# The gates of the first two tiles by a hyperbolic tangent ahead of step 0, and the first x in two transfers

**Profile.** One profiled execution on the slowest core, in us unless ns is written; L12 is line 12 of the kernel. 1 busy time (PEld: TensorE's weight loads), 2 busy tenths in 40 slices (PEclk: granted clock), 3 DMA queues, 4 the chain that ended last, 5 costly groups with the idle time before them and its releaser, 6 DMA issues.

```text
span 1127.2 us, 12082 instructions
## 1 busy us (share of the span) xinstructions
PE 1061.3 (94%) x4608; PEld 875.0 (78%) x4608; DVE 978.2 (87%) x821; ACT 886.3 (79%) x894; POOL 241.8 (21%) x105
## 2 busy tenths in 40 slices
PE   3667899999999999999999999999999999999998
PEld 2555788788888888888888888888888888888776
DVE  5998999899999999899899989989989989878622
ACT  4766888878878888888888788888878887787654
POOL 1322432212122221212122121212222121221000
PEclk9887999999999999999999999999999999999999
DMA  9100001000001000001001000000000000000000
GB/s 322 46 11 27 1 9 30 17 10 28 19 10 28 19 10 29 1 19 38 1 19 37 1 19 20 19 19 19 19 19 19 19 19 1 1 19 1 1 19 19
DMA packets 16600, 27.83 MB, mean 25 GB/s; under 512 B 1184, under 2 KB 6048, under 8 KB 16544
## 3 DMA queue, kind: packets, MB, share of 16 engines
q1 hardware_dynamic: 15856, 25.80, 7.2%
q10 hardware_dynamic: 688, 1.28, 0.3%
HBM read 20.84 MB, written 6.23 MB: 24 GB/s over the span
## 4 chain that ended last, share of the span: by engine, by line
PE 69%; DVE 19%; issue 6%; ACT 5%; DMA 0%; DVEq 0%; ACTq 0%
PE h L198 35%; PE y L198 34%; DVE p_sb L426 3%; DVE lin_sb L423 3%; DVE p_sb L438 3%; DVE g_hi L434 3%; DVE q_sb L436 2%; DVE gate_sb L392 2%; DVE g_lo L440 2%; ACT q_sb L331 1%; ACT relu_sb L323 1%; ACT relu_sb L319 1%; DVE x_lo L416 1%; ACT lin_sb L329 0%; DVE hid_sb L398 0%
## 5 line engine op out<-in xcount | busy, mean ns | idle before, releaser
L511 POOL TENSOR_TENSOR g_lo<-relu_sb,g_hi 128x1024 fp32r<-128x1024 f32 (+1 forms) x85 | 203.4, 2393 | 716.2 <-ACT q_sb L331 696.8
L198 PE MATMUL y<-g_hi,wout_hi 128*128 128x512 f32 (+1 forms) x768 | 302.7, 394 | 33.1 <-DVE g_lo L440 25.6
L198 PE MATMUL h<-x_hi,win_hi 128*128 128x512 f32 (+1 forms) x768 | 302.6, 394 | 29.7 <-DVE x_lo L462 16.3
L198 PE MATMUL h<-x_lo,win_hi 128*128 128x512 f32 (+1 forms) x768 | 301.1, 392 | 0.0
L198 PE MATMUL h<-x_hi,win_lo 128*128 128x512 f32 (+1 forms) x768 | 300.9, 392 | 0.0
L198 PE MATMUL y<-g_lo,wout_hi 128*128 128x512 f32 (+1 forms) x768 | 300.1, 391 | 0.0
L198 PE MATMUL y<-g_hi,wout_lo 128*128 128x512 f32 (+1 forms) x768 | 299.9, 391 | 0.0
L319 ACT ACTIVATE relu_sb<-h 128x1024 f32<-128x1024 f32 (+1 forms) x96 | 97.9, 1019 | 162.3 <-PE h L198 150.2
L198 PEld LDWEIGHTS y<-g_hi,wout_hi 128*128 128x128 f32 x768 | 145.7, 190 | 71.3 <-issue 25.2
L198 PEld LDWEIGHTS h<-x_hi,win_hi 128*128 128x128 f32 x768 | 146.9, 191 | 61.9 <-issue 16.3
L423 DVE TENSOR_TENSOR lin_sb<-lin_sb,h 128x1024 f32<-128x1024 f32 (+1 forms) x96 | 115.8, 1206 | 78.7 <-ACT q_sb L331 78.7
(11 more groups left out here) (36 smaller groups left out, 933.6 us busy)
## 6 DMA issues: line engine op xcount, KB each, us to landing
gate_sb<-f_logit_dram SPq DMA_DIRECT2D x22, 256.0 KB, 2.7
hid_sb<-x_dram SPq DMA_DIRECT2D x11, 512.0 KB, 3.7
out_dram<-y_sb SPq DMA_DIRECT2D x10, 512.0 KB, 2.8
wout_raw<-moe_w_out_dram SPq DMA_DIRECT2D x8, 512.0 KB, 10.5
win_raw<-moe_w_in_dram SPq DMA_DIRECT2D x6, 512.0 KB, 9.6
win_raw<-moe_w_in_dram ACTq DMA_DIRECT2D x2, 512.0 KB, 6.9
out_dram<-y_sb SPq DMA_DIRECT2D x2, 256.0 KB, 2.0
hid_sb<-x_dram SPq DMA_DIRECT2D x1, 448.0 KB, 7.1
```

The source lines that it names most:

```text
L198: last = nc.tensor.matmul(dst, w[wi], m[mi], start=start and i == 0, stop=stop and i == 2)
L511: nc.gpsimd.tensor_tensor(lo, act2, hi.bitcast(F32), ALU.subtract).then_inc(g2lo_done, 1)
```

**Starting point.**

| what | value |
|---|---|
| time, median of 3 (lowest to highest) | 1129.07 us (1128.89 to 1130.97) |
| the profiled execution: its own time, its span | 1129.25 us, 1127.2 us |
| TensorE busy | 1061.3 us (94%) |
| VectorE busy | 978.2 us (87%) |
| ScalarE busy | 886.3 us (79%) |
| GpSimd busy | 241.8 us (21%) |
| first weight piece: rounding on ScalarE, remainder on GpSimd | 1.06 us, 2.35 us |
| moved by DMA from 0 to 60 us | 10.38 MB, mean 173 GB/s |

**Computes.**

```python
sig = 1.0 / (1.0 + np.exp(-f_logit))            # x, f_logit: 6080 tokens x 256, float32
f = lower_bound + (1.0 - lower_bound) * sig
for t in range(S):                              # S = 6080
    h = f[:, t] * h + (1 - f[:, t]) * x[:, t]   # a gated scan over the tokens
    y[:, t] = h
# layer 1, on x = y (d_ff = 2048)
h = x @ w_in                                    # 256 -> 2048
P = a[0] + a[1] * h + a[2] * h**2 + a[3] * h**3
Q = 1.0 + abs(b[0]) * abs(h) + abs(b[1]) * h**2
x = (P / (Q + 1e-06)) @ w_out                   # 2048 -> 256
# layer 2
r = np.maximum(x @ w_in2, 0.0)
out = (r * r) @ w_out2
```

**Change tried.** The gates of tiles 0 and 1 are made by sigmoid(z) = (1 + tanh(z / 2)) / 2: a Tanh pass and an affine pass, both on ScalarE, with no reciprocal. Tile 1's logits go to `y_sb`, which is free at that time, are loaded right behind the first weight piece, and their gate is made before step 0. ScalarE begins with another table set and loads the former one behind the rounding of x. The first x comes in two transfers, one from each of two queues, each ahead of a weight piece. Tiles from 2 on are as before.

```diff
--- before.py
+++ after.py
@@ -66,13 +66,16 @@
         gate_sb = sb("gate_sb", [P, KD, TOK])
         hid_sb = sb("hid_sb", [P, KD, TOK])
         y_sb = sb("y_sb", [P, KD, TOK])
-        coef = sb("coef", [P, 13])
+        coef = sb("coef", [P, 17])
         a_coef = [coef[:, i:i + 1] for i in range(4)]
         b0_abs, b1 = coef[:, 4:5], coef[:, 5:6]
         lb = coef[:, 6:8]
         lb_one = coef[:, 8:10]
         carry = coef[:, 10:12]
         q_one = coef[:, 12:13]
+        lb_mid, lb_half = coef[:, 13:15], coef[:, 15:17]
+
+        EARLY_GATES = 2
 
         h1 = ctx.enter_context(nc.psum_tensor("h1", [P, GC, TOK], F32))
         y1 = ctx.enter_context(nc.psum_tensor("y1", [P, KD, TOK], F32))
@@ -81,13 +84,15 @@
 
         coef_in, coef_ready = sem("coef_in"), sem("coef_ready")
         f_loaded, x_loaded = [sem(f"f_loaded{k}") for k in range(KD)], sem("x_loaded")
+        f1_loaded = [sem(f"f1_loaded{k}") for k in range(KD)]
+        x0_loaded = [sem(f"x0_loaded{k}") for k in range(KD)]
         w_loaded = [sem(f"w_loaded{i}") for i in range(4 * WQ)]
         w_hi, w_lo = sem("w_hi"), sem("w_lo")
         y_stored = sem("y_stored")
 
         up1_done, down1_done, up2_done, down2_done = (sem(k) for k in ("up1_done", "down1_done", "up2_done", "down2_done"))
 
-        gate_exp, gate_plus1, gate_recip, gate_ready = (sem(k) for k in ("gate_exp", "gate_plus1", "gate_recip", "gate_ready"))
+        gate_tanh, gate_exp, gate_plus1, gate_recip, gate_ready = (sem(k) for k in ("gate_tanh", "gate_exp", "gate_plus1", "gate_recip", "gate_ready"))
         gated, scanned, carried = sem("gated"), sem("scanned"), sem("carried")
         x1hi_ready, x1lo_ready = sem("x1hi_ready"), sem("x1lo_ready")
         x1hi_first = [sem(f"x1hi_first{k}") for k in range(KD)]
@@ -150,28 +155,35 @@
             src, (_, _, raw) = piece_of(c)
             eng.dma_start(raw, src).then_inc(w_loaded[c], 16)
 
+        def gate_of(t, k):
+
+            return (y_sb if t == 1 else gate_sb)[:, k, 0:width(t)]
+
         def gate_in(eng, t, k):
-            eng.dma_start(gate_sb[:, k, 0:width(t)], cols_of(t, f_cols)[:, k, :]).then_inc(f_loaded[k], 16)
+            eng.dma_start(gate_of(t, k), cols_of(t, f_cols)[:, k, :]).then_inc(f1_loaded[k] if t == 1 else f_loaded[k], 16)
+
+        def x0_in(eng, k):
+            eng.dma_start(hid_sb[:, k, 0:HEAD], cols_of(0, x_cols)[:, k, :]).then_inc(x0_loaded[k], 16)
 
         @block.sync
         def _(sp):
             def load_f(t, k):
-                need(sp, scanned, KD * (t - 1) + k + 1)
+                sp.wait_ge(scanned, KD * (t - 2 if t == 2 else t - 1) + k + 1)
                 gate_in(sp, t, k)
 
             def load_x(t):
-                need(sp, x1lo_ready, t)
-                if t:
-                    sp.wait_ge(carried, t + 1)
+                sp.wait_ge(x1lo_ready, t)
+                sp.wait_ge(carried, t + 1)
                 sp.dma_start(hid_sb[:, :, 0:width(t)], cols_of(t, x_cols)).then_inc(x_loaded, 16)
 
-            load_f(0, 0)
+            gate_in(sp, 0, 0)
             sp.dma_start(coef[:, 0:8], coefs).then_inc(coef_in, 16)
-            load_x(0)
+            x0_in(sp, 0)
+            load_piece(sp, 0)
+            for k in range(KD):
+                gate_in(sp, 1, k)
             for c in range(2, len(pieces) // 2):
                 load_piece(sp, c)
-            for k in range(KD):
-                load_f(1, k)
             load_x(1)
             for c in range(len(pieces) // 2, len(pieces)):
                 load_piece(sp, c)
@@ -181,10 +193,14 @@
                 if s == 3 and 0 <= t - 2 < TILES - 1:
                     sp.wait_ge(y_ready, t - 1)
                     sp.dma_start(cols_of(t - 2, out_cols), y_sb[:, :, 0:width(t - 2)]).then_inc(y_stored, 16)
-                if s == 6 and t + 2 < TILES:
+                if n == 0:
+                    for k in range(KD):
+                        load_f(2, k)
+                if s == 6 and 2 < t + 2 < TILES:
                     load_f(t + 2, 0)
                 if s == 7 and t + 2 < TILES:
-                    load_f(t + 2, 1)
+                    if t:
+                        load_f(t + 2, 1)
                     load_x(t + 2)
             for d in range(KD):
                 sp.wait_ge(y_last[d], 1)
@@ -269,21 +285,31 @@
 
         @block.scalar
         def _(act):
-            act.preload_act_table_set("natural_log_exp_and_others")
+            act.preload_act_table_set("exp_and_others")
             gate_in(act, 0, 1)
-            for c in range(2):
-                load_piece(act, c)
+            x0_in(act, 1)
+            load_piece(act, 1)
+
+            def tanh_gate(t, k):
+                act.wait_ge(f1_loaded[k] if t else f_loaded[k], 16)
+                g = gate_of(t, k)
+                act.activation(g, g, ACT.Tanh, scale=0.5).then_inc(gate_tanh, 1)
+
+            def affine_tanh(t, k):
+                act.wait_ge(gate_tanh, KD * t + k + 1)
+                g = gate_of(t, k)
+                act.activation(g, g, ACT.Identity, scale=lb_half[:, k:k + 1], bias=lb_mid[:, k:k + 1]).then_inc(gate_ready, 1)
 
             def exp_gate(t, k):
-                act.wait_ge(f_loaded[k], 16 * (t + 1))
-                g = gate_sb[:, k, 0:width(t)]
+                act.wait_ge(f_loaded[k], 16 * t)
+                g = gate_of(t, k)
                 act.activation(g, g, ACT.Exp, scale=-1.0).then_inc(gate_exp, 1)
-                act.wait_ge(gate_exp, KD * t + k + 1)
+                act.wait_ge(gate_exp, KD * (t - EARLY_GATES) + k + 1)
                 act.activation(g, g, ACT.Identity, bias=1.0).then_inc(gate_plus1, 1)
 
             def affine_gate(t, k):
-                act.wait_ge(gate_recip, 2 * (KD * t + k + 1))
-                g = gate_sb[:, k, 0:width(t)]
+                act.wait_ge(gate_recip, 2 * (KD * (t - EARLY_GATES) + k + 1))
+                g = gate_of(t, k)
                 act.activation(g, g, ACT.Identity, scale=lb_one[:, k:k + 1], bias=lb[:, k:k + 1]).then_inc(gate_ready, 1)
 
             def x1_round(t):
@@ -341,15 +367,20 @@
                 act.activation(r, r, ACT.Exp, scale=-1.0).then_inc(recip_done, 1)
 
             for k in range(KD):
-                exp_gate(0, k)
+                tanh_gate(0, k)
+            act.wait_ge(coef_ready, 1)
+            for k in range(KD):
+                affine_tanh(0, k)
             round_piece(0)
-            act.wait_ge(coef_ready, 1)
-            for k in range(KD):
-                affine_gate(0, k)
+            for k in range(KD):
+                tanh_gate(1, k)
             for k in range(KD):
                 act.wait_ge(scanned, k + 1)
                 act.activation(x1[0][:, k, 0:HEAD], hid_sb[:, k, 0:HEAD], ACT.Copy).then_inc(x1hi_first[k], 1)
+            act.preload_act_table_set("natural_log_exp_and_others")
             round_piece(1)
+            for k in range(KD):
+                affine_tanh(1, k)
 
             for n in range(GROUPS + LAG_DOWN2 + STEPS):
                 t, s = divmod(n, STEPS)
@@ -369,15 +400,13 @@
                     reciprocal(n - 1)
                 if n + 2 < len(pieces):
                     round_piece(n + 2)
-                if n == 0:
-                    exp_gate(1, 0)
-                if s == 1 and t + 1 < TILES:
+                if s == 1 and EARLY_GATES <= t + 1 < TILES:
                     exp_gate(t + 1, 1)
                 if s == 3 and 0 <= t - 2 < TILES - 1:
                     y_copy(t - 2)
-                if s == 4 and t + 1 < TILES:
+                if s == 4 and EARLY_GATES <= t + 1 < TILES:
                     affine_gate(t + 1, 0)
-                if s == 5 and t + 1 < TILES:
+                if s == 5 and EARLY_GATES <= t + 1 < TILES:
                     affine_gate(t + 1, 1)
                 if s == 7 and t + 2 < TILES:
                     exp_gate(t + 2, 0)
@@ -387,14 +416,14 @@
         def _(dve):
             def reciprocal_part(t, i):
                 half = width(t) // 2
-                dve.wait_ge(gate_plus1, KD * t + i // 2 + 1)
-                part = gate_sb[:, i // 2, i % 2 * half:(i % 2 + 1) * half]
+                dve.wait_ge(gate_plus1, KD * (t - EARLY_GATES) + i // 2 + 1)
+                part = gate_of(t, i // 2)[:, i % 2 * half:(i % 2 + 1) * half]
                 nc.vector.reciprocal(part, part).then_inc(gate_recip, 1)
 
             def scan(t, k):
-                hid, f = hid_sb[:, k, 0:width(t)], gate_sb[:, k, 0:width(t)]
+                hid, f = hid_sb[:, k, 0:width(t)], gate_of(t, k)
                 dve.wait_ge(gate_ready, KD * t + k + 1)
-                dve.wait_ge(x_loaded, 16 * (t + 1))
+                dve.wait_ge(x_loaded if t else x0_loaded[k], 16 * max(t, 1))
                 nc.vector.scalar_tensor_tensor(out=hid, in0=f, scalar=1.0, in1=hid, op0=ALU.subtract, op1=ALU.mult,
                                                reverse0=True).then_inc(gated, 1)
                 dve.wait_ge(gated, KD * t + k + 1)
@@ -446,14 +475,13 @@
```

(25 more changed lines are left out.)

**Effect.** Change in run time: -0.17%.

| | before | changed |
|---|---|---|
| time, median of 12 runs each (lowest to highest) | 1130.66 us (1128.89 to 1132.53) | 1129.25 us (1125.55 to 1129.69) |
| ratio, 95% interval | | 0.9983 (0.9976 to 0.9991) |
| the profiled execution: time, span | 1129.25 us, 1127.2 us | 1129.44 us, 1127.6 us |

The account below looks back on a forecast made before the run. The prediction took VectorE to bound the first tile's steps and TensorE the kernel afterwards. Gains of 4.0 us at the start and 4.8 us from reciprocals, 8.8 us, turned 1129.07 into 1120.3 us, range 1116.5 to 1124.0.

Parts of the forecast that it names:

- all removed: First tile: three of tile 1's four reciprocals, at 36.37, 53.34 and 62.53 us in the chain, leave it, 4.8 us gained.
- VectorE bounds the steps of the first tile.: First tile's steps: VectorE bounds them and ScalarE is not the limit, so removing reciprocals from the chain gains 4.8 us.
- Sum 4.0 + 4.8, kept to the end.: Whole kernel: 4.0 us from the start plus 4.8 us from the reciprocals, 8.8 us, kept as TensorE bounds it afterwards.
- The way to a slower end that was named: Before 120 us: low TensorE clock in more on-path stretches, some 2 us in each of five or six; slower 0.03.
- TensorE starts near 12.3 us, 4.0 us gained.: Start: TensorE could start at 11.2 us without the reciprocals, plus about one microsecond of ScalarE waiting, instead of 16.33.
- taken to have landed: Start: x would likely have landed by 6.3 us, thanks to its new place ahead of the weights.
- taken to be done near 10.5 us: Start: the weights' affines, rounding (1.06 us) and GpSimd's remainder (2.35 us) end near 10.5 us, allowing the early TensorE start.
- ScalarE's wait for the second tile's logits costs about a microsecond.: Start: ScalarE awaits these logits before rounding x; they share the saturated DMA with two weight pieces, costing about one microsecond.
- The second table load: Start: ScalarE's second table load was to fit under the first matmuls.
- The fourth reciprocal gives nothing.: First tile: the remaining one of tile 1's four reciprocals falls in an idle stretch, so its removal gains nothing.
- the two terms: The forecast's two gains: 4.0 us from TensorE's earlier start and 4.8 us from three reciprocals of tile 1.

**Why the prediction was wrong.**

The direction was right, the size was not: 1120.3 us were forecast, in a range of 1116.5 to 1124.0, and 1129.25 us were measured. The main cause is that the 4.8 us of three reciprocals, forecast as "all removed" from the path, are given back, because TensorE's granted clock is low in these steps of the changed kernel (0.82 and 0.83 from 40 to 80 us, where it was 0.91). With the clock held high by extra matmuls the changed kernel takes 0.9921 of the time of the kernel before (1120.94 us), and with four dummy reciprocals besides 0.9959 (1126.25 us): there the reciprocals cost 4.3 us. At the granted clock the changed kernel with the four dummies takes 0.9981 (1127.06 us), no more than the 0.9983 without them. The rest of the miss is the start, 1.9 us gained in place of 4.0 us.

Step by step:

- "VectorE bounds the steps of the first tile." Right for the kernel before: with the clock held high there, it reaches step 5 only 0.25 us earlier, all of it from TensorE's start. In the changed kernel a step's own VectorE work is 7.7 us (from 26.77 to 34.49). In that time TensorE has to make two sets of twelve matmuls and ScalarE two passes of 2.0 us together. At the full clock this is 2.45 + 2.45 + 2.0 = 6.9 us and fits; with one set at the low clock, 4.82 + 2.90 + 2.0 = 9.7 us, it does not. The difference of 2.0 us is nearly the wait that the changed kernel shows at step 3 (2.26 us). In the kernel before the same way was shorter, as more of it ran at the full clock: the two sets took 6.3 us there, and 4.9 us in place of 7.4 us on the way to step 5. At those clocks it comes to 8.3 us and 6.9 us, 0.6 us above VectorE's 7.7 us in one case and below it in the other; the reciprocals hid the 0.6 us. These are estimates from the rows of single executions, and why the clock was granted less in the new rhythm stays open. This was the step that failed: the way round TensorE and ScalarE was not measured against the one that was being shortened, and its clock was taken to stay.
- "Sum 4.0 + 4.8, kept to the end." The lead was 3.5 us at step 2 and -0.2 us at step 11 in the profiled executions. The losses came with TensorE's low clock: 2.3 us between steps 2 and 3, 1.0 us between steps 7 and 8, about 2 us between steps 10 and 11, where twelve matmuls took 4.61 us that had taken 3.03 us. The last of these is a matter of the two executions, and not of the reciprocals: this step took 10.35 us in the profiled execution of the kernel before, one of its shorter, and 12.0 to 12.3 us in every other one, those with the extra matmuls too, whose clock fell there as well. Over all runs 1.9 us were kept. The Trainium skill, "TensorE: Matmul & The Clock Gate", Part 1, says that the low clock is TensorE's default and that its activity releases it; the traces agree, as with extra matmuls in the idle stretches the clock is 1.00 from 30 to 105 us and as granted it is 0.50 to 0.83 over most of them.
- The way to a slower end that was named (the low clock in more of the stretches on the path, at some 2 us each) was the right mechanism with the wrong weight: it was given 3 chances in 100 of making the kernel slower, and no term in the sum. To hold the clock high was worth 7.0 us in the changed kernel and 2.1 us in the kernel before: the low clock cost the changed kernel 4.9 us more.
- "TensorE starts near 12.3 us, 4.0 us gained." The removal of the reciprocals did bring the scans forward by 4.2 us. They waited 1.3 us for x, which was taken to have landed, but that did not set the start, as they ended at 10.75 us and the rounding of x began at 11.77 us. The start was 14.42 us, 1.9 us gained. The term that was mis-sized is the weights, taken to be done near 10.5 us. The first piece, now behind x and beside the second tile's logits, landed at 9.74 us; 1.06 us of rounding and 2.35 us of GpSimd bring that to 13.25 us. With the transfers behind it on its own queue held back, and the second tile's tanh passes behind the rounding of x, it landed at 8.44 us, TensorE started at 13.17 us, and the kernel took 1126.52 us, 0.9970 of the kernel before.
- "ScalarE's wait for the second tile's logits costs about a microsecond." There was no such wait: the logits were there when ScalarE came to them at 10.73 us. The two tanh passes ended at 11.86 us and delayed the rounding of x. GpSimd was busy until 13.25 us, and VectorE's split of x ended 1.0 us after that, as it did with the tanh passes moved behind the rounding (13.03 us, with GpSimd busy until 12.00 us), so the delay seems to have cost little; no run moved these passes alone. The second table load took 1.28 us, from 12.81 us, and lay beside this split, ahead of the first matmul and not under it as forecast; it held nothing up.
- "The fourth reciprocal gives nothing." Right as far as the traces tell: the wait at step 1 grew from 0.53 us to 2.19 us with its removal, and step 1 kept the 1.9 us of the start and no more.

With the clock high the two terms are 2.5 us for the start (ratios of 0.9981 and 0.9959) and 4.3 us for the reciprocals (0.9959 and 0.9921), so the arithmetic of the second was near for a clock that this kernel does not get.

**What to carry to other kernels.**

Before time is credited for work taken off the engine that bounds a stage, add up the next-longest way round the same step, once with TensorE at the clock that its rows show in that stage and once at the low one: the gain ends where that way begins, and the change can itself lower the clock on it, as it did here. A TensorE that is idle for long in a stage bounded by another engine can be slow when its turn comes, and extra matmuls in its idle stretches can be worth more than the change itself (7.0 us against 1.9 us here). When transfers are put in front of others, write down the new landing time of what they push back, and follow that operand to the first use as well.

**What the runs showed of the hardware.**

The time from the first matmul after an idle stretch to the rise of the clock differs from case to case. Both kernels left TensorE idle for 7.2 us ahead of the second set of matmuls of step 2. In the kernel before, the matmuls then sped up after 3 us, in the changed one only after 5.7 us. TensorE's timeline of the kernel before:

```profile
36.54 0.71 PE L198 MATMUL y<-g_hi,wout_hi 128*128 128x448 f32 x1 [7.20 <-DVE g_lo L440]
...
39.29 0.49 PE L198 MATMUL y<-g_lo,wout_hi 128*128 128x448 f32 x1
39.62 0.36 PE L198 MATMUL y<-g_hi,wout_lo 128*128 128x448 f32 x1
```

and of the changed kernel:

```profile
34.62 0.71 PE L214 MATMUL y<-g_hi,wout_hi 128*128 128x448 f32 x1 [7.23 <-DVE g_lo L469]
...
39.98 0.49 PE L214 MATMUL h<-x_hi,win_lo 128*128 128x448 f32 x1
40.31 0.37 PE L214 MATMUL h<-x_hi,win_hi 128*128 128x448 f32 x1
```

So two kernels of the same work get different shares of the low clock, and one kernel does from run to run: the changed one took 1125.55 us at a mean clock of 0.985 and 1129.44 us at 0.980.

VectorE's pass with two inputs from SBUF appears to stand still while GpSimd makes its own. The first half of x_lo, 128x448, takes 0.61 us alone, in the kernel before. It took 1.38 us in the changed kernel (from 12.36, GpSimd busy until 13.25) and 2.48 us with weight piece 0 held first (from 10.01, GpSimd busy until 12.00); both ended 0.5 us after GpSimd did. The Trainium skill, "GPSIMD Engine Reference", Key points, says that GpSimd shares its SBUF interfaces with VectorE and contends with instructions that have two SBUF inputs; the traces agree, and here the two seem to have taken turns. No run changed this alone.
